# Attention scores as 64x64 weight tiles over 192 keys instead of 64x128 weight tiles over 128 keys

### What does this kernel compute?

```python
B, H, S, D = (4, 8, 576, 64)          # q, k, v
scores = (1 / np.sqrt(D)) * np.matmul(q, k.transpose(0, 1, 3, 2))
rel = pos[:, None] - pos[None, :]
slopes = 2.0 ** (-8.0 * (np.arange(H) + 1) / H)
mask = (rel >= 0) & (rel < 128)
scores = np.where(mask, scores - slopes * np.abs(rel), -1e9)
attn = softmax(scores)                # over the keys
x = (attn @ v)                        # to (B*S, 512)
...
x = soft_moe(x, phi, w1, w2)          # 8 experts of 4 slots, 512 -> 1024 -> 512
h = x @ w_in                          # 512 -> 2048
return (h * clip(h + 3, 0, 6) / 6) @ w_out
```

### What was edited?

The queries of a block are split in two halves of 64. A score matmul now has as its weights 64 queries of one head (64x64, partitions of its head by the columns of its half), and as its moving operand only the keys that the half can see: columns 0 to 191 of the 256 for the first half and 64 to 255 for the second. `k_t` is laid out with its ring inside the pair, so that the block before and the block itself are neighbours and one matmul can span both; where the ring wraps (block number a multiple of 3) there are two matmuls for them. A unit that is not the first of its batch has 8 matmuls of 192 columns (before: 8 of 128), or 16 of 64 and 128 columns where the ring wraps; in the first block of a batch 4 of 64 columns and 4 of 128 (before: 4 of 128). In the 64-row block at a batch's end only the first half exists. The columns that are never written are filled once with the identity, by `fill_unused`, which stands in for `occupy` in three places at the start: 4 matmuls instead of 5, none instead of 1, and 4 instead of 2. The copies to `k_t` on ScalarE and VectorE change only in their address.

```diff
-    k_t = place("k_t", [P, KRING, PAIRS, P], early + 12288)
+    k_t = place("k_t", [P, PAIRS, KRING, P], early + 12288)
...
-                act.activation(k_t[:, n % KRING, :, 0:R], ps_b[:, :].rearrange("p (a m) -> p a m", m=P)[:, :, 0:R],
+                act.activation(k_t[:, :, n % KRING, 0:R], ps_b[:, :].rearrange("p (a m) -> p a m", m=P)[:, :, 0:R],
...
-                parts = ([(0, P, n - 1)] if n % TILES else []) + [(P, R, n)]
                 for i in range(2):
                     a = 2 * half + i
-                    for c0, keys, nk in parts:
-                        for j in range(2):
-                            side = j * HD
-                            o = i * 2 * P + c0
-                            ins = pe.matmul(ps_s[m % 2][0:R, j, o:o + keys], q_t[side:side + HD, n % 2, a, 0:R],
-                                            k_t[side:side + HD, nk % KRING, a, 0:keys], start=True, stop=True)
+                    for rows, c0, c1 in ((0, 0, P + HD), (HD, HD, 2 * P)):
+                        if rows >= R:
+                            continue
+                        if n % TILES == 0:
+                            runs = [(P, c1, n)]
+                        elif n % KRING:
+                            runs = [(c0, c1, n - 1)]
+                        else:
+                            runs = [(c0, P, n - 1), (P, c1, n)]
+                        for first, last, nk in runs:
+                            key = first - (P if nk == n else 0)
+                            for j in range(2):
+                                side, o = j * HD, i * 2 * P
+                                ins = pe.matmul(ps_s[m % 2][rows:rows + HD, j, o + first:o + last],
+                                                q_t[side:side + HD, n % 2, a, rows:rows + HD],
+                                                k_t[side:side + HD, a, :, :].rearrange("p r c -> p (r c)")
+                                                [:, nk % KRING * P + key:nk % KRING * P + key + last - first],
+                                                start=True, stop=True)
                 ins.then_inc(scored, 1)
...
+            def fill_unused(i):
+
+                for j in range(2):
+                    whole = ps_s[i][:, j, :]
+                    pe.matmul(whole[:, P + HD:3 * P - HD], ident[:, :], ident[:, :], start=True, stop=True)
+                    pe.matmul(whole.rearrange("p (x y) -> p x y", y=HD)[:, 0:8:7, :], ident[:, :],
+                              ident[:, :].rearrange("p (x y) -> p x y", y=HD), start=True, stop=True)
+
             pe.wait_ge(ident_ready, 1)
-            occupy(5, bank[5])
+            fill_unused(0)
...
             turn_half(q_in, ps_a, 1, q_ld[0], q_turned)
-            occupy(1, bank[5])
             for m in range(UNITS - 1):
                 if m == 0:
                     scores(0)
                     turn_half(k_in, ps_b, 1, k_ld[0], k_turned)
-                    occupy(2, bank[5])
+                    fill_unused(1)
                     scores(1)
```

More of the change, by code:

```diff
@@ L544, in _ @@
             act.wait_ge(k_turned, 1)
-            act.activation(k_t[:, 0, 2:4, :], ps_b[:, CHUNK:2 * CHUNK].rearrange("p (a m) -> p a m", m=P),
+            act.activation(k_t[:, 2:4, 0, :], ps_b[:, CHUNK:2 * CHUNK].rearrange("p (a m) -> p a m", m=P),
                            ACT.Copy).then_inc(k_copied, 1)
@@ L661, in _ @@
             dve.wait_ge(k_half_turned, 1)
-            dve.tensor_copy(k_t[:, 0, 0:2, :], ps_b[:, 0:CHUNK].rearrange("p (a m) -> p a m", m=P))\
+            dve.tensor_copy(k_t[:, 0:2, 0, :], ps_b[:, 0:CHUNK].rearrange("p (a m) -> p a m", m=P))\
                .then_inc(k_half_copied, 1)
@@ L763, in _ @@
                     dve.wait_ge(k_turned, 2)
-                    dve.tensor_copy(k_t[:, 1, :, :], ps_b[:, :].rearrange("p (a m) -> p a m", m=P))\
+                    dve.tensor_copy(k_t[:, :, 1, :], ps_b[:, :].rearrange("p (a m) -> p a m", m=P))\
                        .then_inc(k_copied, 1)
```

### What did one profiled run look like?

How to read it: one execution, slowest core, us unless ns; L and a number is a source line. 1 busy time by engine, 2 the same in 40 slices (tenths; PEclk the granted TensorE clock), 3 DMA queues, 4 the chain that set the end, 5 groups by cost and what they waited for, 6 DMA issues and landing times.

```text
span 419.4 us, 9756 instructions
## 1 busy us (share of the span) xinstructions
PE 410.2 (98%) x3472; PEld 333.6 (80%) x3472; DVE 243.5 (58%) x716; ACT 213.8 (51%) x610; POOL 48.4 (12%) x97
## 2 busy tenths in 40 slices
PE   8799999999999999999999999999999999999996
PEld 7688888888888876537688888888888888888885
DVE  4568888778778786305686444444444444353532
ACT  4878878777677731004585343433434343434341
POOL 2333133233213310200000000000000000000000
PEclk9999999999999999999999999999999999999999
DMA  9968989899699798999701000010101000010101
GB/s 176 256 187 247 260 248 236 250 235 274 178 234 263 243 335 314 390 386 396 290 2 51 0 31 21 0 50 0 50 0 50 0 21 29 0 50 0 50 0 52
DMA packets 76164, 61.37 MB, mean 146 GB/s; under 512 B 57952, under 2 KB 57952, under 8 KB 76128
## 3 DMA queue, kind: packets, MB, share of 16 engines
q1 hardware_dynamic: 74032, 60.37, 48.1%
q10 hardware_dynamic: 2096, 0.52, 0.7%
HBM read 56.16 MB, written 4.72 MB: 145 GB/s over the span
## 4 chain that ended last, share of the span: by engine, by line
PE 93%; ACT 4%; issue 1%; DVE 1%; POOL 0%; POOLq 0%
PE probs_turned L1277 23%; PE out_turned L1277 22%; PE scores L997 7%; PE probs_turned L1006 5%; PE scores L1263 4%; PE out_turned L1022 4%; PE routes L1050 4%; PE out_turned L1026 3%; PE scores L1172 3%; PE scores L1197 3%; ACT probs L526 3%; PE turns L1037 2%; PE turns L959 2%; PE probs_turned L1317 1%; PE routes L976 1%
## 5 line engine op out<-in xcount | busy, mean ns | idle before, releaser
L898 DVE SCALAR_TENSOR_TENSOR g<-u,scores 128x512 f32<-128x512 f32 x71 | 48.9, 688 | 97.4 <-ACT u L590 97.4
L595 ACT ACTIVATE g_hi<-g 128x512 fp32r<-128x512 f32 x71 | 44.9, 632 | 110.0 <-PE out_turned L1277 109.9
L526 ACT ACTIVATE probs<-probs,rowmin 128x128 f32<-128x128 f32 (+1 forms) x160 | 61.9, 392 | 1.3 <-DVE rowmin L682 1.3
L1277 PE MATMUL probs_turned<-w_out_hi,g_hi 128*128 128x512 f32 x136 | 53.8, 396 | 0.0
L1277 PE MATMUL probs_turned<-w_out_lo,g_hi 128*128 128x512 f32 x136 | 53.0, 395 | 0.0
L1277 PE MATMUL probs_turned<-w_out_hi,g_lo 128*128 128x512 f32 x136 | 53.0, 389 | 0.0
L1277 PE MATMUL out_turned<-w_out_hi,g_hi 128*128 128x512 f32 x136 | 52.9, 389 | 0.0
L1277 PE MATMUL out_turned<-w_out_hi,g_lo 128*128 128x512 f32 x136 | 52.9, 389 | 0.0
L1277 PE MATMUL out_turned<-w_out_lo,g_hi 128*128 128x512 f32 x136 | 52.3, 389 | 0.0
L904 DVE TENSOR_TENSOR g_lo<-g,g_hi 128x512 fp32r<-128x512 f32 x71 | 48.6, 685 | 1.8 <-ACT g_hi L595 1.8
L590 ACT ACTIVATE u<-scores 128x512 f32<-128x512 f32 x71 | 41.4, 583 | 0.6 <-PE scores L1263 0.6
(11 more groups left out here) (189 smaller groups left out, 645.7 us busy)
## 6 DMA issues: line engine op xcount, KB each, us to landing
weight_ring<-in_moe_w_dram SPq DMA_DIRECT2D x30, 1024.0 KB, 7.9
out_dram<-y SPq DMA_DIRECT2D x18, 256.0 KB, 2.0
weight_ring<-in_moe_w_out_dram SPq DMA_DIRECT2D x8, 512.0 KB, 12.9
q_in<-in_q_dram SPq DMA_DIRECT2D x15, 256.0 KB, 4.7
k_in<-in_k_dram SPq DMA_DIRECT2D x14, 256.0 KB, 4.6
v_in<-in_v_dram SPq DMA_DIRECT2D x11, 256.0 KB, 5.0
weight_extra<-in_moe_w_dram SPq DMA_DIRECT2D x2, 1024.0 KB, 7.5
weight_ring<-in_moe_w_in_dram SPq DMA_DIRECT2D x8, 256.0 KB, 10.4
```

The source lines that it names most:

```text
L526: act.activation(probs[0:R, m % 2, h, :], probs[0:R, m % 2, h, :], ACT.Exp, bias=rowmin[0:R, m % 2, h:h + 1], scale=-1.0, accum_out=rsum[0 ...
L595: act.activation(g_hi[:, p % 2, :], g_sb[:, p % 4, :], ACT.Copy).then_inc(ghi_ready, 1)
L898: dve.scalar_tensor_tensor(out=g_sb[:, p % 4, :], in0=u_sb[:, p % 2, :], scalar=6.0, in1=bank[p % 4], op0=ALU.min, op1=ALU.mult).then_inc( ...
L1277: return pe.matmul(bank[4 + kk][:, :], g[:, p % 2, i * CHUNK + kk * P:i * CHUNK + (kk + 1) * P], w[:, c, :], start=(p == 0 and i == 0 and ...
```

### How long did it take before?

| | before |
|---|---|
| median of 3 runs | 421.44 us |
| the profiled execution's span | 419.4 us |
| TensorE busy | 410.2 us (98%) |
| TensorE weight loads | 333.6 us (80%) |
| VectorE busy | 243.5 us (58%) |
| ScalarE busy | 213.8 us (51%) |
| score matmuls (line 997), 576 instructions | 40.7 us busy, mean 278 ns |

### Did it help?

New time over old: 0.9936, so faster.

The changed kernel takes 419.05 us (median of 4 runs, 417.67 to 419.56) against 421.36 us before (421.06 to 421.98): ratio 0.9936, 95% interval 0.9923 to 0.9949. It is faster: by 2.3 us as the two medians have it, where 5.1 us were forecast. The ratio on record is not the quotient of these two medians (0.9945); by it the gain is 2.7 us, by its interval 2.1 to 3.2 us.

The account below looks back on a forecast made before the run. The prediction took TensorE to set the pace almost everywhere, with ScalarE close behind in attention. Of 8.5 us saved on TensorE it counted 4.3 plus 1 us, with 0.2 us either way at the start: about 416.3 us, range 413 to 421.

Parts of the forecast that it names:

- Four quarters run at once, 0.75 us a unit: Attention's full units: four 64x64 score tiles run side by side, taking a unit from 1.09 to about 0.75 us, 0.34 less.
- The forecast for wrapped units: Score products where the ring wraps: twice the matmuls with the same columns save perhaps 0.2 us in 8 units, 1.6 us.
- the slower way of the prediction: Score products: quarters differing in rows and columns run only two at a time, about 1.4 us a unit, 427 us; slower 0.16.
- 8.5 us off TensorE: Score work TensorE loses in all: 5.5 us in full units, 1.6 in wrapped ones, 1.4 in first and last blocks.
- flat 0.1 us: First and last blocks of the batches: about 0.1 us saved in each of 14 units, 1.4 us.
- 0.05 us set aside for loading weights: Full units: weight loading adds 0.05 us to the matmul time, within the unit of about 0.75 us.
- ScalarE's loop leaves the even units next to nothing: Even attention units: ScalarE's loop ends at 72.25 us, the next turning starts at 72.31, so almost nothing to gain.
- the odd half in full: Odd attention units, with routing on TensorE and room: their whole saving shortens the path, 4.3 us.
- a quarter of the even half: Even attention units: a quarter of the saving outside the odd half shortens the path, 1 us.
- The row that the forecast read: One even unit's timeline: ScalarE's loop from 68.95 to 72.25 us, next turning at 72.31, taken as the even units' margin.
- The filling at the start costs or gives 0.2 us: Kernel start: filling the unused columns changes the time by 0.2 us either way.

### Why was the prediction right in direction and too large in size?

**What the gain is and where the rest went.** The kernel is faster because four score matmuls of 64x64 weights run side by side in different quarters of the array: a full unit of eight fp32 matmuls fell from 1.09 to 0.81 us although each has 192 columns instead of 128. The score instructions of all units together save 5.9 us of TensorE's time: 16 times 0.28, 8 times 0.21 where the ring of keys wraps, next to nothing in 8 units of the 64-row blocks, and 8 times 0.05 lost in the first blocks. About 1 us more comes from six units whose score matmuls start before the 64x64 products with v ahead of them have. Of these 6.9 us, 3.8 reached the path (4.1 us in an execution without a late wait for q and k), since ScalarE sets the pace in about half the units; and 1.2 us were given back at the start. That makes 2.6 to 2.9 us; measured were 2.3 us by the medians (421.36 to 419.05) and 2.7 us by the ratio of 0.9936.

**"Four quarters run at once, 0.75 us a unit" was right.** The experts' products, four tiles of 32 columns each at 1.7 ns a column, were a fair guide: 0.81 us measured. Near the start of a full unit four score instructions are at work in the same moment, in a 64-row block two and in a full unit before the change two; the first two kinds take 0.8 us each, though one has twice the products. When the order of the same matmuls was changed so that neighbours used the same quarters, the units where the ring wraps rose from 0.88 to 1.21 us and the kernel to 420.29 us; shorter loads of the smaller weights (median 133 ns against 188) can't do that, since they stayed the same. Full units kept 0.82 us in that order; why is open. The forecast for wrapped units, 0.2 us saved, was right too. The Trainium skill, "TensorE: Matmul & The Clock Gate", section "Why this matters for your kernels", says that tiles which differ in rows and tiles which differ in columns compose; by that rule the slower way of the prediction, two at a time and 427 us, was not to be expected, and this trace agrees, with four at once.

**"8.5 us off TensorE" was the mis-sized term: it was 5.9, or 6.9 with the overlap that nobody had counted.** Full units gave 0.28 and not 0.34 us, 1 us in all. The larger error was the flat 0.1 us for each of 14 units of first and last blocks (there are 16), which no row stood behind: 1.4 us forecast, 0.4 us lost in the first blocks and 0.2 us won in the last. The 0.05 us set aside for loading weights had no row either. A 64-row block has only two quarters in use before and after, and one operand of 192 columns takes as long as two of 128 and 64: 0.81 and 0.79 us. A first block had 4 matmuls and now has 8: 0.55 against 0.60 us.

**"ScalarE's loop leaves the even units next to nothing" was right as a mechanism, and too sharp between even and odd.** Behind the turning of an even unit the next q and k are turned too, and ScalarE copies q besides its exponentials. The forecast let 5.3 of 8.5 us through: the odd half in full, 4.3 us, and a quarter of the even half, 1 us. Up to the 36th turning the odd half brought 2.6 us and the even one 1.2. The row that the forecast read, 3.36 us from turning to turning, was of a 64-row block, whose scores the change doesn't shorten. Of the twelve even stretches in which the scores are shortened, four kept the length that they had (3.36 us, with TensorE now idle 0.36 to 0.43 us for the exponentials), seven became 0.14 to 0.22 us shorter, and one had the late wait. In the odd half there was less to win than was forecast, and the units before 20 us won nothing, because there the exponentials set the pace in both kernels. That the share that came through, 55 to 59%, is near the forecast's 62% is in part luck. TensorE's weight loads waited 8.0 us for exponentials between 20 and 145 us where they had waited 1.8. Without every fourth exponential in both kernels the distance between them grew from 2.3 to 5.2 us (418.92 and 413.73 us), and the stretch of attention from the fourth turning on became 5.96 us shorter by the change, of some 6.2 us that its units save. That rules out transfers, or TensorE's fixed order, as what held back most of the rest. A wait of 0.6 us for the last q and k showed in one execution of the change alone.

**"The filling at the start costs or gives 0.2 us" was wrong: it costs 1.2 us.** TensorE now fills the columns that are never written with identity products, 4, none and 4 in three places where it had 5, 1 and 2. With the old start put back into the changed kernel, and the fills moved to VectorE, it took 417.79 us against 419.05; with the new start alone in the kernel before it took 1.0029 times as long (1.0017 to 1.0042). The forecast gave no row for its 0.2 us. In this stretch TensorE may be running at half its later pace: the same identity products take 0.43 us until it comes to full speed and 0.22 us after. In three profiled executions with the old start the first turning came at 9.56 to 9.88 us, in five with the fills at 9.55 to 11.84 us: the new start is not always slow, it is slow when TensorE comes to full speed late. By the trace's first clock record that was at 5.7 to 6.4 us with the old start and at 5.1, 5.2, 6.5, 8.3 and 10.6 us with the fills, and in each group the first turning of the probabilities came the later, the later this was. Putting back the two identity products that were dropped left the median where it was (419.11 us), so too little work in those two places is at most part of it. Whether the longer second fill, the form of the fills or the place of the gaps decides it was not separated.
The misses in the full units, in the short blocks and at the start have one sign, and the range of 413 to 421 us held the result only in its upper part.

### What carries over to other kernels?

Matmuls with 64 rows of contraction and 64 columns of weights can run four at a time; keep neighbours in the queue in different quarters (worth 0.33 us in the units with 16 matmuls here, and nothing in those with 8), and count for each unit how many quarters it uses, also for the short blocks, before giving it a gain. When another engine's loop is within a few hundredths of a microsecond of the unit's length, a faster unit may be worth nothing; read that margin in units that the change really shortens, and in more than one. Price work that is added to the first microseconds at the slow rate of TensorE, and give filling that needs no matmul to an engine that idles there.

### What did the runs show of the hardware?

- Four fp32 matmuls with 64x64 weights in four quarters and 192 columns take 0.40 us together (8 in 0.81 us); two pairs in the two quarters of a 64-row block take 0.79 us. Within the unit groups of four start 0.16 us apart; in the kernel before, pairs of 128 columns started 0.11 us apart.
- With 16 matmuls of 64 and 128 columns in a unit the order is worth 0.33 us (0.88 and 1.21 us); with 8 of 192 columns it is worth 0.01 us.
- TensorE came to full pace at anything between 5.1 and 10.6 us of the execution, with the granted clock shown as 1.00 throughout. After an idle time of 1.74 us at 11 to 13 us the clock fell from 2.4 to 1.2 GHz in one profiled execution (0.81 on average over 5 us), which lengthened that unit from 3.35 to 4.47 us. Others had the same idle time without it (1.75 and 1.76 us).
- fp32 score matmuls of 64x64 weights start before 64x64 products with v that stand ahead of them in the program (82.78 against 82.86 us), and such a stretch is 0.16 us shorter than the score instructions alone explain.
